# Row maximum kept in PSUM, a new order for the first pair's units and loads, and weighted values in two pieces a head

**Profile.** The page is one execution under the profiler, slowest core; times in us unless marked ns, Lnnn a source line. Parts: engine busy times, 40 slices in busy tenths (PEclk is TensorE's granted clock), DMA queues, the critical chain, the costliest instruction groups (busy, mean ns, idle before and its releaser), DMA issues.

```text
span 913.2 us, 13555 instructions
## 1 busy us (share of the span) xinstructions
PE 882.1 (97%) x4970; PEld 765.7 (84%) x4970; DVE 383.8 (42%) x723; ACT 414.9 (45%) x698; POOL 364.3 (40%) x284
## 2 busy tenths in 40 slices
PE   7899999999988799999999999999999999999997
PEld 6567666666657799999999999999889899999996
DVE  6777776767746512222222222212233233233222
ACT  5777777777754133434344344413452232232222
POOL 5441443113600166785565655599752101000000
PEclk9999999999999799999999999999999999999999
DMA  6744573455311134755656535353522100000000
GB/s 165 179 109 117 133 173 95 114 133 122 116 53 64 38 128 154 242 190 173 219 172 220 166 128 176 115 192 120 175 92 70 58 23 23 34 0 0 35 1 36
DMA packets 67830, 103.98 MB, mean 114 GB/s; under 512 B 32788, under 2 KB 34836, under 8 KB 67764
## 3 DMA queue, kind: packets, MB, share of 16 engines
q1 hardware_dynamic: 52672, 72.75, 27.8%
q0 software_dynamic: 5488, 15.51, 5.4%
q10 hardware_dynamic: 9604, 14.88, 5.0%
HBM read 64.61 MB, written 20.81 MB: 94 GB/s over the span
## 4 chain that ended last, share of the span: by engine, by line
PE 89%; DVE 4%; ACT 2%; issue 2%; DMA 1%; POOL 1%; SPq 0%; ACTq 0%; DVEq 0%; POOLq 0%
PE psS L983 16%; PE psS L1135 15%; PE psS L1150 10%; PE psS L1001 8%; PE psS L831 7%; PE psV L858 6%; PE psT L844 6%; PE psV L1150 5%; PE psV L1001 4%; PE psM L1001 4%; PE psT L1016 1%; PE psM L791 1%; PE psT L962 1%; PE psM L785 1%; DVE neg_max L1221 1%
## 5 line engine op out<-in xcount | busy, mean ns | idle before, releaser
L574 POOL TENSOR_TENSOR W<-staged,W 128x1024 fp32r<-128x1024 f32 x80 | 191.7, 2397 | 126.3 <-ACT W L1637 106.9
L983 PE MATMUL psS<-xT_hi,W 128*128 128x416 f32 x512 | 142.2, 359 | 1.1 <-DVE xT_lo L1419 1.1
L1135 PE MATMUL psS<-x2T_hi,W 128*128 (+1 forms) x512 | 132.5, 340 | 0.0
L1221 DVE TENSOR_REDUCE neg_max<-psS 128x1 f32<-128x768 f32 x96 | 91.8, 957 | 36.7 <-PE psS L831 35.3
L1561 ACT ACTIVATE prob<-psS,exp_arg 128x768 f32<-128x768 f32 x96 | 95.5, 994 | 22.0 <-DVE exp_arg L1224 21.6
L1425 DVE SCALAR_TENSOR_TENSOR hT_lo<-psS,hT_hi 128x416 fp32r<-128x416 f32 x64 | 37.9, 591 | 155.5 <-ACT hT_hi L1630 155.5
L831 PE MATMUL psS<-W 128*128 128x384 f32 x384 | 92.3, 362 | 7.2 <-ACT prob L1561 4.5
L1570 ACT ACTIVATE probT<-psT 128x768 f32<-128x768 f32 x96 | 77.9, 812 | 46.0 <-PE psT L844 45.2
L1135 PEld LDWEIGHTS psS<-x2T_hi,W 128*128 128x128 f32 x512 | 93.0, 188 | 5.2 <-POOL W L574 0.4
L831 PEld LDWEIGHTS psS<-W 128*128 128x128 f32 x384 | 62.3, 188 | 40.8 <-issue 31.5
L983 PEld LDWEIGHTS psS<-xT_hi,W 128*128 128x128 f32 x512 | 92.8, 188 | 2.4 <-issue 1.2
(11 more groups left out here) (263 smaller groups left out, 1408.4 us busy)
## 6 DMA issues: line engine op xcount, KB each, us to landing
staged<-in_moe_w SPq DMA_DIRECT2D x64, 512.0 KB, 3.6
ys_dram<-x_sb ACTq DMA_DIRECT2D x68, 208.0 KB
W<-q_parts SPq DMA_DIRECT2D x15, 384.0 KB, 4.1
W<-k_hi SPq DMA_DIRECT2D x15, 384.0 KB, 5.5
staged<-in_moe_w_in SPq DMA_DIRECT2D x8, 512.0 KB, 3.8
staged<-in_moe_w_out SPq DMA_DIRECT2D x8, 512.0 KB, 3.6
v_raw<-in_v SPq DMA_DIRECT2D x8, 384.0 KB, 3.2
x_dram<-x_sb SPq DMA_DIRECT2D x2, 1536.0 KB, 7.0
```

The costliest lines, as they stand in the source:

```text
L574: nc.gpsimd.tensor_tensor(W[:, at + BLOCK:at + BLOCK + CH], staged[:, n % 2], W[:, at:at + CH].bitcast(F32), ALU.subtract).then_inc(s_spli ...
L983: mm = nc.tensor.matmul(psS[:, 0, f % 2, 0:TM], W[:, at:at + P], x[:, t % 2, c], start=c == 0 and n == 0, stop=c == DC - 1 and n == 2)
L1135: mm = nc.tensor.matmul(psS[:, 0, f % 2, 0:GN], W[:, at:at + P], x[:, bass.ds(buf + c * GN, GN)], start=c == 0 and n == 0, stop=c == DC - ...
L1221: nc.vector.tensor_reduce(neg_max[:, o, 0:1], psS[:, o, :, 0:HALF], mybir.AxisListType.XY, ALU.max, negate=True).then_inc(s_stat, 1)
```

**Old kernel.**

| what | before |
|---|---|
| median of 3 runs | 916.29 us (913.41 to 917.07) |
| profiled execution, its own time / span | 914.97 us / 913.2 us |
| TensorE busy in the span | 882.1 us (97%) |
| VectorE / ScalarE / GpSimd busy | 383.8 / 414.9 / 364.3 us |
| TensorE busy from 100 to 150 us | 49.61 of 50 us |
| TensorE busy from 220 to 240 us | 18.27 of 20 us |
| row maximum, 96 times, mean | 957 ns |
| bias and scale, 96 times, shortest / median / longest | 160 / 160 / 2149 ns |
| exponential, 96 times, mean | 994 ns |
| copy of transposed values, 96 times, mean | 812 ns |

**Reference program.**

```python
# q, k, v: (2, 8, 768, 64) float32; proj: (64, 6)
q_bits = einsum('bhsd,dk->bhsk', q, proj) > 0        # six sign bits, so 64 buckets
k_bits = einsum('bhsd,dk->bhsk', k, proj) > 0
mask = q_bucket[..., :, None] == k_bucket[..., None, :]
scores = where(mask, q @ k.T / sqrt(64), -1e9)
scores = scores - scores.max(-1)
attn = exp(scores);  attn = attn / (attn.sum(-1) + 1e-9)
x = attn @ v                                          # then, as (1536, 512):
x = moe(x)      # 8 experts, two for each token, weights 512x1024 and 1024x512
out = ffn(x)    # 512 -> 2048 -> 512, g = h * sigmoid(1.702 h)
```

**Patch.**

1. The row maximum is written into two spare columns of the score bank in PSUM instead of an SBUF tile. VectorE sets the second of them to 1.0 once at the start. The operation for bias and scale, which read the SBUF tile twice, now reads a constant SBUF tile of two numbers and the PSUM columns, and the comparison is turned round.
2. In the first pair of units that run inside the steps (pair 1), the six units run in steps 0, 1, 2, 4, 5, 6 as in all later pairs, instead of 1 to 6, and the match planes of q are written two after step 2's unit and two a step later instead of all four together. The loads of pair 2's raw q and of pair 1's v are issued behind the copies of the stacked k of pair 1 instead of ahead of them.
3. The product of a head with v, six chunks of 128 keys, is issued as chunks 0-2 in step 2 and chunks 3-5 in step 5 of the next head, instead of two chunks each in steps 1, 3 and 5.

```diff
--- before.py
+++ after.py
@@ -28,11 +28,10 @@
     UNITS = 8
     LATER_UNITS = 6
     UNIT_STEPS = {0: 0, 1: 1, 2: 2, 4: 3, 5: 4, 6: 5}
-    FIRST_STEPS = {1: 0, 2: 1, 3: 2, 4: 3, 5: 4, 6: 5}
     PLANES = {2: (0, 1), 3: (2, 3), 6: (4,), 7: (5, 6), 8: (7,)}
-    FIRST_PLANES = {3: (0, 1, 2, 3), 6: (4,), 7: (5, 6), 8: (7,)}
     PS = 2 * NT
-    CHUNKS = NT // 2
+    PIECES = {2: (0, 1, 2), 5: (3, 4, 5)}
+    CHUNKS = len(PIECES)
     HALF = S // 2
     SCALE = 1.0 / float(D) ** 0.5
 
@@ -133,7 +132,7 @@
             turned = tmp(c, "turned", [P, S])
             hash_w = tmp(c, "hash_w", [P, 2, D])
             thr_w = tmp(c, "thr_w", [P, 4])
-            neg_max = tmp(c, "neg_max", [P, 2, 2])
+            no_match = tmp(c, "no_match", [P, 2])
             exp_arg = tmp(c, "exp_arg", [P, 2, 2])
             row_sum = tmp(c, "row_sum", [P, 2, NT])
             row_den = tmp(c, "row_den", [P, NT])
@@ -228,6 +227,10 @@
                 at = 2 * BLOCK + n * S if n < 6 else 2 * BLOCK + (n + 2 * NT) * S
             return W[:, at:at + S]
 
+        def neg_max(o):
+
+            return psS[:, o, 0, HALF:HALF + 2]
+
         def stacks(slot, which):
 
             if slot < 2:
@@ -291,7 +294,7 @@
         s_qkhi = sem("s_qkhi"); s_qklo = sem("s_qklo")
         s_ud = sem("s_ud")
         s_S = sem("s_S")
-        s_stat = sem("s_stat")
+        s_stat = sem("s_stat"); s_one = sem("s_one")
         s_bias = sem("s_bias")
         s_exp = sem("s_exp")
         s_T = sem("s_T")
@@ -417,7 +420,7 @@
 
         def unit_at(n):
 
-            return n // PS + 1, (FIRST_STEPS if n < PS else UNIT_STEPS).get(n % PS, -1)
+            return n // PS + 1, UNIT_STEPS.get(n % PS, -1)
 
         def attention_over(eng):
 
@@ -497,7 +500,7 @@
                             upper, lower, which = hi[rows, None, :].bitcast(F32).to_broadcast([D, 2, S]), lo[rows].bitcast(F32), KA
                         sp.dma_start(stacks(slot, which)[0:D].bitcast(F32).rearrange("p (a n) -> p a n", a=2), upper).then_inc(s, 16)
                         sp.dma_start(stack(slot, which)[D:P].bitcast(F32), lower).then_inc(s, 16)
-                    if pr and u == 2:
+                    if u == (4 if pr == 1 else 2) and pr:
                         if pr + 1 < PAIRS:
                             load_raw(pr + 1, 0)
                         load_v(pr)
@@ -544,7 +547,7 @@
             nc.gpsimd.memset(ones_col[:], 1.0).then_inc(s_const, 1)
             nc.gpsimd.memset(sclK, 1.0).then_inc(s_const, 1)
             nc.gpsimd.memset(hash_m[:].bitcast(F32), 0.0).then_inc(s_const, 1)
-            nc.gpsimd.memset(neg_max[:], 1.0).then_inc(s_const, 1)
+            nc.gpsimd.memset(no_match[:], NO_MATCH).then_inc(s_const, 1)
             pool.wait_ge(s_const, 7)
             nc.gpsimd.affine_select(out=ident[:], in_=ident[:], compare_op=ALU.not_equal, fill=1.0, base=0,
                                     pattern=[[-1, P]], channel_multiplier=1).then_inc(s_const, 1)
@@ -853,7 +856,7 @@
                         at_least(pe, s_norm, hd)
                     else:
                         pe.wait_ge(s_ud, drained(PAIRS, 0))
-                for c in (2 * part, 2 * part + 1):
+                for c in tuple(PIECES.values())[part]:
                     for half in range(2):
                         last = nc.tensor.matmul(av_bank(hd)[half * D:(half + 1) * D, 0:HALF],
                                                 v_raw[:, hd // 2 % 2, hd % 2, c * D:(c + 1) * D],
@@ -873,6 +876,7 @@
                     nc.tensor.matmul(psS[:, 0, 0, 0:P], ident[:], ident[:], start=True, stop=True)
 
             pe.wait_ge(s_const, 8)
+            pe.wait_ge(s_one, 1)
             unread(6)
             for u in range(UNITS):
                 first_unit(u)
@@ -889,8 +893,8 @@
                     unit(pr, u)
                 if t == 0 and hd >= 2:
                     back(hd - 2)
-                if t % 2 and hd:
-                    weighted(hd - 1, t // 2)
+                if t in PIECES and hd:
+                    weighted(hd - 1, t // 3)
             for part in range(CHUNKS):
                 weighted(HEADS - 1, part)
             back(HEADS - 2)
@@ -1167,6 +1171,7 @@
 
         @block.vector
         def _(dve):
+            nc.vector.memset(psS[:, :, 0, HALF + 1:HALF + 2], 1.0).then_inc(s_one, 1)
             for side in range(2):
                 for n in range(2):
                     nc.vector.memset(sign[:, side, n:n + 1], (1.0 / SCALE, 1.0)[side] * (1.0 if n == side else -1.0)).then_inc(s_sign, 1)
@@ -1218,11 +1223,13 @@
             def statistics(n):
                 o = n % 2
                 dve.wait_ge(s_S, n + 1)
-                nc.vector.tensor_reduce(neg_max[:, o, 0:1], psS[:, o, :, 0:HALF], mybir.AxisListType.XY, ALU.max, negate=True).then_inc(s_stat, 1)
+                nc.vector.tensor_reduce(neg_max(o)[:, 0:1], psS[:, o, :, 0:HALF], mybir.AxisListType.XY, ALU.max, negate=True).then_inc(s_stat, 1)
                 dve.wait_ge(s_stat, n + 1)
                 at_least(dve, s_exp, n - 1)
-                nc.vector.scalar_tensor_tensor(exp_arg[:, o], neg_max[:, o, 0:1].to_broadcast([P, 2]), NO_MATCH, neg_max[:, o],
-                                               ALU.is_lt, ALU.mult).then_inc(s_bias, 1)
+                if n < 2:
+                    dve.wait_ge(s_one, 1)
+                nc.vector.scalar_tensor_tensor(exp_arg[:, o], no_match[:], neg_max(o)[:, 0:1], neg_max(o),
+                                               ALU.is_gt, ALU.mult).then_inc(s_bias, 1)
 
             def denominators(hd):
                 dve.wait_ge(s_exp, NT * (hd + 1))
@@ -1262,7 +1269,7 @@
                 if n:
                     pr, at = (n - 1) // PS + 1, (n - 1) % PS
                     if pr < PAIRS:
-                        for i in (FIRST_PLANES if pr == 1 else PLANES).get(at, ()):
+                        for i in PLANES.get(at, ()):
                             planes(pr, i // 4, i // 2 % 2, i % 2)
                 if n + 2 < STEPS:
                     statistics(n + 2)
```

**Forecast.** TensorE was taken to set the pace in the attention stage, up to about 264 us. Terms 2.8 + 2.8 - 0.5 = 5.1 us off 916.3 gave 911.2; predicted 911.0 us, range 906.5 to 915.5.

**Effect.** The kernel needs nearly the same time, 0.25% more.

The changed kernel takes 917.45 us (median of 14 runs, 916.21 to 919.86) against 915.17 us (14 runs, 913.41 to 917.16): ratio 1.0025, 95% interval 1.0015 to 1.0035, so 1.4 to 3.2 us slower. The profiled execution took 918.45 us with a span of 916.7 us.

What follows compares the result with a forecast made beforehand.

Steps and rivals of the forecast that it cites:

- the maximum: Bias operation: with the maximum read from PSUM, stretched instances vanish and 2.8 us of TensorE's 4.5 us waits come back.
- the first pair's new order: First pair: the 2.1 us wait for stacked keys goes whole, about 0.7 of 1.4 us for planes: 2.8 us.
- the two pieces: Product with v: about 0.25 us new wait some ten times, 2.5 us lost, 2 us won in changeovers, net 0.5 lost.
- some 12 us of waits: Attention stage up to about 264 us: TensorE's named idle waits, nearly every microsecond of them a microsecond of the total.
- The case named for the other side: Bare steps stall in every head, 0.3 us or more, 32 places, 10 us, maximum still held up: 921 us; slower given 0.04.
- nothing behind the attention should absorb a gain: Stage behind the attention: it is also TensorE's, so the whole 5.1 us should reach the total.

Runs made afterwards that it cites:

- mixed: Changed kernel with five pieces in each pair's second head and the last pair, three pieces of two in other first heads: 910.49 us, ratio 0.9940.

**Why the prediction was wrong.**

The forecast was 911.0 us, 5.1 us faster than the median of that time, by three terms: 2.8 us from the maximum, 2.8 us from the first pair's new order, 0.5 us lost to the two pieces. Measured were 2.3 us slower (917.45 against 915.17 us).

**The main cause: the product with v in two pieces costs 6 us.** With that part alone the kernel took 920.56 us against 915.27 (4.8 to 7.3 us slower); with three pieces put back in the changed kernel it took 912.70. The mechanism had been named: with two steps in a row that hold only scores and transposes, 1.56 us, TensorE catches up with ScalarE, which needs 1.80 us. The changeover saved was right as well, 2.09 us for a piece of three chunks against 1.5 x 1.44 = 2.16 us, or 0.14 us a head and 2.1 us in all. What failed was the size of the loss, put at 0.25 us in some ten places, 2.5 us. By the end of the attention the kernel is 4.96 us behind in the trace of that part alone, so with the 2.1 us saved the waits cost about 7 us. TensorE's listed waits rise from 12.0 us in 17 places to 18.2 us in 35. Three things were left out:

- The transposes already waited for ScalarE's copy in 10 places, 3.6 us. The forecast spoke of some 12 us of waits, but the lines it priced add up to 8.0 us, and this was the line it passed over. With the two pieces alone the transposes wait in 20 places, 7.0 us.
- ScalarE is not the only engine TensorE catches up with. The unit behind the two bare steps needs a bank that VectorE has not yet read, once in each of six more pairs, 1.6 us. When VectorE's four planes were put in one go the unit's wait went, and the next scores waited for the exponential instead: 918.55 us, no gain.
- A listed wait is not the whole cost. In the changed kernel the transposes come 1.24 us behind their scores where a wait of 0.29 us is listed, and 0.82 us behind them where none is, so 0.42 us are lost. That is why the listed waits rise by 6.2 us and the kernel loses about 7.

That bare steps in a row cost time was shown from both sides: with one piece a head, and so five bare steps in a row, the kernel takes 944.7 us; with five pieces the transposes' waits are 0.6 us. But their number is not all. With the two pieces in steps 1 and 4 instead of 2 and 5 there are as many bare steps in a row, and the kernel takes 932.0 us; TensorE waits 9.9 us there for the next pair's stacked keys (1.7 us in the changed kernel) and 6.6 us for VectorE's match planes (2.9 us). The place of the pieces beside the units counts too.

**The maximum: the mechanism was right, the pool of waits was not.** It was read that VectorE's bias operation competes with GpSimd for SBUF. Left in SBUF but otherwise in the new form, it is still held up in 17 of 96 cases, up to 2400 ns; with the maximum in PSUM never, 224 ns at the longest. But the 4.5 us that TensorE waited for the exponential were all put down to that, and 3.1 us of them lie before 48 us, where the first steps fill the pipeline. The other 1.4 us came back: the attention ends 1.42 us earlier with that part alone. The total gained 1.2 us (0.4 to 2.0) by its ratio of 0.9987, where 2.8 us had been forecast.

**The first pair: both gains came, and a new wait was overlooked.** Forecast 2.8 us, measured 2.0 us (0.9978 of the kernel before, 1.1 to 2.9 us), and 2.24 us at step 12. The 2.1 us wait for the stacked keys went whole, and the planes' wait fell from 1.4 to 0.8 us, close to the 0.7 us forecast. But the units' earlier start has a price of its own. At 18 us TensorE waits for a bank that VectorE still reads for the very first pair's planes, 1.25 us in the changed kernel and 1.18 us with the new order alone. In the changed kernel, the unit with its wait, then what VectorE does until then:

```profile
18.23 0.52 PE L788 MATMUL psM<-ident,q_raw 128*128 128x128 f32 x3 [1.25 <-DVE W L1220]
```

```profile
17.39 0.69 DVE L1220 TENSOR_SCALAR W<-psM,thr 64x384 fp32r<-64x384 f32 x1
```

**The case named for the other side** had been that the bare steps stall in every head, with the maximum still held up, for 921 us. Its first half is what happened, at about 7 us instead of the 10 us it allowed; its second half, the maximum still held up, did not happen, and that is worth 1.2 us.

**Where the parts meet.** They add: -1.2 - 2.0 + 6.0 = +2.8 us against +2.3 measured (1.4 to 3.2). The forecast also said that nothing behind the attention should absorb a gain. That does not hold trace by trace: with the maximum alone the attention ends 1.42 us earlier, and the second expert tile begins only 0.21 us earlier. What lies between them, the routing, varies by up to 1.9 us; the last part says what is known of that.

**What to carry to other kernels.**

When a long piece of TensorE work is cut into fewer, larger pieces, count not the work but the steps left bare between them: the busiest other engine's time for a step (here 1.80 us, against 1.56 us for a bare step) must be covered in every step, not on average over a head. Put small pieces in the steps that hold nothing else and large ones where units already fill the step. Here that took TensorE from 200.92 us busy in 205, with three pieces everywhere and the other two parts of the change, to 204.96 us, and the kernel from 0.9970 to 0.9940 of the kernel before. And before a wait is put down to a cause, split its total by time: most of the waits for the exponential lay where the cause did not act.

**What the runs showed of the hardware.**

- A VectorE operation of two elements a partition took 160 ns with a constant threshold and a broadcast SBUF input, and 221 ns with the threshold read from a column, whether that column lies in SBUF or in PSUM. Which of the two differences makes the 61 ns was not separated.
- A stretched VectorE operation ends with GpSimd's: 2.40 us from 238.51 us beside 2.35 us from 238.54 us, with two SBUF inputs of two elements a partition. With one of them in PSUM none of 96 was stretched, in any of the traces.
- Writing the maximum to PSUM instead of SBUF cost 8 ns (957 to 965 ns), and reading it there nothing over SBUF (221 ns for both).
- TensorE's clock gave part of the loss in the trace of the changed kernel. Its last head, where at the end no scores are left to fill the steps (4.41 us busy of the 6 us from 256 us on), then runs at a granted clock of 0.72 over the next 6 us, with 0.50, the lower level of 1.2 GHz, from 263 to 266 us; the other traces stay at 2.4 GHz in their last head. First that window, then the chain in it:

```profile
262.00:268.00 6.00, 5.61 (x26) 2.69 (x28) 0.83 (x3) 1.06 (x2) 0.00 (x0) 0.72 0.01 3
```

```profile
262.39 1.21 PE psT L847 x6
263.61 3.36 PE psV L861 x12
```

  The same transposes and the same piece take 0.84 and 2.09 us at full clock, so 1.6 us are the clock's. With the pieces alone (4.02 us busy of 6 from 262 us on) the clock did not fall, so it is not a fixed part of this change.
- The routing behind the attention takes 65.9 to 67.8 us over the fourteen traces, from the last product with v to the transposes for the second expert tile. It is 66.2 us in the kernel before, 67.4 us with the maximum alone, 67.6 with three pieces and 67.3 mixed. How early the attention ends does not fix it: with the first pair's new order the attention ends at 261.89 us and the routing takes 66.1 us; with the units of that order alone it ends at 261.79 us and the routing takes 67.5 us. The granted clock is 0.50 from 302 to 308 us in both, and from 308 to 310 us it is 0.84 in the first and still 0.50 in the second. In the trace with the maximum alone, the clock falls to 0.50 at 298 us, in the kernel before at 301 us, and a group of 24 small matmuls there takes 3.40 us instead of 2.89. Each of these is one execution, and executions of one kernel differ by 2 us and more. That the clock makes all of the difference was not tested.
